# Mixing output in 512 and 64 columns at once, six zero products in front, and another order of VectorE's work

### What does this kernel compute?

```python
# attention, B, H, S, D = 4, 8, 576, 64
q_d = q.reshape(B, H, Sd, factor, D).mean(axis=3)      # k_d, v_d alike; Sd = 144
out_up = np.repeat(sm_attn(q_d, k_d, v_d), 4, axis=2)
scores = np.where(np.abs(pos[:, None] - pos[None, :]) < 4, scale * (q @ k^T), -1e9)
x = out_up + softmax(scores) @ v                       # as (batch, seq, 512)
# mixing and first network, U: (576, 32), V: (32, 576)
h = x.transpose(0, 2, 1) @ U @ V
u = x + h.transpose(0, 2, 1)
x = u + np.maximum(u @ w_ch1, 0.0) @ w_ch2
# second network
h = np.maximum(x @ w_in, 0.0)
gate = sigmoid(conv3(h, conv_w))
out = (h * gate) @ w_out
```

### What does the change do?

For the first 13 of the 16 pairs the mixing output is made in 512 columns (the whole of bank 4) and 64 columns (a free piece of bank 6), one product right after the other; the second one waits no longer for an addition, and the attention product that writes bank 6 waits for the addition of the 64 columns. The last three pairs keep their halves of 288. VectorE adds both parts one after the other, in rounds 4 and 5 behind the subtraction of the maxima and later ahead of it. Its pooling of q and k in rounds 2 to 4 comes between the two steps of the sums, so ahead of `guards` and `reciprocals`. The mask products of a round no longer wait for q and k. The zero products ahead of the first round are six in place of nine.

```diff
+        LAST = NP - 3
+        def u_cols(n):
+            return ((0, 512), (512, SEQ)) if n < LAST else ((0, TN), (TN, SEQ))
         def u_ps(n, s):
+            if n < LAST:
+                return ps[:, 4, :] if s == 0 else ps[:, 6, D_AT + GH:D_AT + GH + SEQ - 512]
             return ps[:, 6 if (n, s) in ((NP - 3, 1), (NP - 2, 0), (NP - 1, 0)) else 4, 0:TN]
@@ local_scores
-                pe.wait_ge(qk_loaded[r], 16 * (n // RING + 1))
                 if n >= 1:
                     pe.wait_ge(lsub_ready, n)
                 for h in range(2):
                     t.matmul(sl[:, h, :, :], idb[:], mask[:], start=True, stop=False, skip_group_check=True)
+                pe.wait_ge(qk_loaded[r], 16 * (n // RING + 1))
@@ local_output
+                if n >= 3:
+                    pe.wait_ge(u_stored, 2 * (n - 3) + 2)
@@ mix_up
-                pe.wait_ge(zlo_ready, n + 1)
-                pe.wait_ge(vm_made, 2)
-                if n < NP - 3:
+                if s == 0 or n >= LAST:
+                    pe.wait_ge(zlo_ready, n + 1)
+                if n == 0:
+                    pe.wait_ge(vm_made, 2)
+                if n < LAST:
                     if s == 0:
                         pe.wait_ge(plt_ready, n + 4)
-                    else:
-                        pe.wait_ge(u_stored, 2 * n + 1)
...
-                t.matmul(u_ps(n, s), z4[:, n % 2, :], vm4[:, s * TN:(s + 1) * TN], start=True,
-                         stop=True).then_inc(u_ready, 1)
+                cols = slice(*u_cols(n)[s])
+                t.matmul(u_ps(n, s), z4[:, n % 2, :], vm4[:, cols], start=True, stop=True).then_inc(u_ready, 1)
@@ TensorE's order
-            keep_busy(9)
+            keep_busy(6)
...
                     mix_up(n - 5, 0)
+                    mix_up(n - 5, 1)
...
-                if n >= 5:
-                    mix_up(n - 5, 1)
@@ VectorE: guarded_sums cut into local_sums and guards
-            def guarded_sums(n):
+            def local_sums(n):
                 dve.wait_ge(lexp_ready, n + 1)
                 v.tensor_reduce(sums..., AX_X, ALU.add).then_inc(lsum_ready, 1)
+            def guards(n):
                 dve.wait_ge(lsum_ready, n + 1)
...
@@ VectorE's order
+                if n in (4, 5):
+                    less_maxima(n)
                 if n >= 5:
                     add_mix(n - 5, 0)
-                if n == 4:
-                    less_maxima(n)
+                    add_mix(n - 5, 1)
                 if n >= 4:
                     residual_z(n - 4)
-                if n < NP and n != 4:
+                if n < 4 or 6 <= n < NP:
                     less_maxima(n)
...
                     pooled_maxima(n)
-                if n >= 5:
-                    add_mix(n - 5, 1)
                 if n < NP:
-                    guarded_sums(n)
+                    local_sums(n)
+                if n < 5 and n + 1 not in EARLY:
+                    pool_qk(n + 1)
+                if n < NP:
+                    guards(n)
...
                     reciprocals(n)
-                    if n + 1 not in EARLY:
-                        pool_qk(n + 1)
```

More of the change, by code:

```diff
@@ L1018, in add_mix @@
                 dve.wait_ge(u_ready, 2 * n + s + 1)
-                at = n // PAIRS * XB + s * TN
-                tok = xt[:, n % PAIRS, at:at + TN]
+                at = n // PAIRS * XB
+                tok = xt[:, n % PAIRS, at + u_cols(n)[s][0]:at + u_cols(n)[s][1]]
                 v.tensor_tensor(tok, u_ps(n, s), tok, ALU.add).then_inc(u_stored, 1)
```

### What did one profiled run look like?

How to read it: one execution, slowest core, us unless ns; L and a number is a source line. 1 busy time by engine, 2 the same in 40 slices (tenths; PEclk the granted TensorE clock), 3 DMA queues, 4 the chain that set the end, 5 groups by cost and what they waited for, 6 DMA issues and landing times.

```text
span 726.5 us, 12383 instructions
## 1 busy us (share of the span) xinstructions
PE 717.5 (99%) x5035; PEld 632.7 (87%) x5038; DVE 296.6 (41%) x534; ACT 232.9 (32%) x531; POOL 174.9 (24%) x246
## 2 busy tenths in 40 slices
PE   8899999999999999999999999999999999999998
PEld 4788888988888888888888888888888888888887
DVE  6899984211221122111221122111393756649291
ACT  4677763111201121011210120101282735537270
POOL 7889879960000000000000004343100000000000
PEclk9999999999999999999999999999999999999999
DMA  9866524540000000000000001210001000010101
GB/s 352 282 211 232 214 84 112 137 115 1 1 0 1 1 0 1 1 1 0 1 1 0 1 1 48 68 45 15 0 1 43 10 27 27 1 52 2 53 0 53
DMA packets 17191, 39.87 MB, mean 55 GB/s; under 512 B 2032, under 2 KB 4592, under 8 KB 17136
## 3 DMA queue, kind: packets, MB, share of 16 engines
q1 hardware_dynamic: 17136, 39.09, 16.4%
HBM read 34.35 MB, written 4.72 MB: 54 GB/s over the span
## 4 chain that ended last, share of the span: by engine, by line
PE 98%; DVE 1%; issue 1%; ACT 0%
PE ps L496 28%; PE ps L498 28%; PE ps L497 28%; PE ps L605 3%; PE ps L561 2%; PE ps L512 1%; PE ps L525 1%; PE ps L591 1%; PE ps L665 1%; PE ps L535 1%; PE ps L627 1%; PE ps L572 1%; PE ps L544 1%; PE ps L506 1%; PE ps L577 1%
## 5 line engine op out<-in xcount | busy, mean ns | idle before, releaser
L1034 DVE SCALAR_TENSOR_TENSOR h_lo<-ps,h_hi 128x462 fp32r<-128x462 f32 (+1 forms) x80 | 51.1, 639 | 314.7 <-ACT h_hi L844 314.7
L844 ACT ACTIVATE h_hi<-ps 128x462 fp32r<-128x462 f32 (+1 forms) x80 | 44.5, 557 | 336.8 <-PE ps L498 336.8
L496 PE MATMUL ps<-x_hi,wa_a 128*128 128x462 f32 (+1 forms) x320 | 119.6, 374 | 0.0
L497 PE MATMUL ps<-x_lo,wa_a 128*128 128x462 f32 (+1 forms) x320 | 119.4, 373 | 0.0
L498 PE MATMUL ps<-h_hi,wb 128*128 128x462 f32 (+1 forms) x320 | 119.2, 373 | 0.0
L498 PE MATMUL ps<-x_hi,wa_a 128*128 128x462 f32 (+1 forms) x320 | 119.2, 372 | 0.0
L496 PE MATMUL ps<-h_hi,wb 128*128 128x462 f32 (+1 forms) x320 | 119.1, 372 | 0.0
L497 PE MATMUL ps<-h_lo,wb 128*128 128x462 f32 (+1 forms) x320 | 118.6, 371 | 0.0
L439 POOL CAST wa_a<-stage 128x512 fp32r<-128x512 f32 x16 | 9.8, 614 | 296.1 <-PE ps L498 296.1
L496 PEld LDWEIGHTS ps<-x_hi,wa_a 128*128 128x128 f32 x320 | 60.4, 189 | 7.1
L497 PEld LDWEIGHTS ps<-x_lo,wa_a 128*128 128x128 f32 x320 | 60.5, 189 | 6.8
(11 more groups left out here) (104 smaller groups left out, 1040.1 us busy)
## 6 DMA issues: line engine op xcount, KB each, us to landing
stage<-w_slots SPq DMA_DIRECT2D x48, 256.0 KB, 2.7
qk<-qk_t SPq DMA_DIRECT2D x16, 586.0 KB, 4.7
vg<-v_grp SPq DMA_DIRECT2D x16, 384.0 KB, 5.7
vw<-v_win SPq DMA_DIRECT2D x16, 320.0 KB, 3.0
out_t<-ostage SPq DMA_DIRECT2D x12, 231.0 KB, 2.0
out_t<-ostage SPq DMA_DIRECT2D x4, 230.5 KB, 2.0
out_t<-ostage SPq DMA_DIRECT2D x4, 230.0 KB, 2.1
um<-u_mix SPq DMA_DIRECT2D x1, 320.0 KB, 8.3
```

The source lines that it names most:

```text
L496: t.matmul(dst, w_lo, a_hi, start=start, stop=False)
L497: t.matmul(dst, w_hi, a_lo, start=False, stop=False)
L844: a.activation(h_hi[:, m % 4, 0:TILES[tile]], h_ps(m, TILES[tile]), ACT.Relu).then_inc(hhi_ready, 1)
L1034: v.scalar_tensor_tensor(h_lo[:, m % 4, 0:w], h_ps(m, w), 0.0, h_hi[:, m % 4, 0:w].bitcast(F32), ALU.max, ALU.subtract).then_inc(hlo_ready, 1)
```

### What were the times without the change?

| | before |
|---|---|
| median of 3 runs | 728.84 us (728.42 to 729.76) |
| the profiled execution | 728.35 us, span 726.5 us |
| PE busy | 717.5 us (99%) |
| VectorE (DVE) busy | 296.6 us (41%) |
| ScalarE (ACT) busy | 232.9 us (32%) |
| GpSimd (POOL) busy | 174.9 us (24%) |
| chain that ended last, by engine | PE 98%, DVE 1%, issue 1% |

### Faster or slower?

About level: a run takes 0.46% more time than it did.

The changed kernel takes 731.42 us (730.73 to 732.57) against 728.39 us of the kernel before (medians of six runs each, the three of the table above among the latter): a ratio of 1.0046, 95% interval 1.0035 to 1.0056. It is slower by 3 us, where 2.3 us faster had been forecast. The profiled spans are 728.9 and 726.5 us.

A forecast was written before the change was run, and what follows sets the result against it. The prediction took VectorE to bound the attention front, coupled in a loop with a nearly full TensorE. Gains of 1.2 (coupling), 0.7 (start) and 0.4 us (VectorE's order) sum to 2.3 us: 726.5 us, range 724.2 to 728.9.

The forecast's parts named there:

- The start: Before the first maxima: three zero products fewer (1.34 us), masks and scores earlier but in the slow phase; 0.7 us gained.
- VectorE's order in the first rounds: First rounds: VectorE's new order hides the 0.31 us wait before one reciprocal; 0.4 us gained in all.
- sets the pace: Front's steady stretch: VectorE, busy 9.87 us of 10 and issuing back to back, sets the pace; TensorE nearly as full.
- the 2.4 us of the upper end: Steady pairs: most that cutting the coupling could gain over twelve pairs; the estimate was 1.2 us, the lower end nothing.
- VectorE's work hardly changes: Mixing additions: columns stay 576 per pair, two 0.45 us additions become a longer and a shorter one.
- What goes is the coupling: Steady pairs: transposes no longer wait for the second addition, VectorE meets finished products; 0.1 us per pair, 1.2 over twelve.
- The old loop: Steady pairs: TensorE's token transposes follow VectorE's second mixing addition; the next first addition waits 0.21 us for TensorE.
- The route to the slower side: Later reciprocals and longer slow phase stall GpSimd's normalisation and first pairs about 2 us: 730.4 us; chance of slower 0.05.

### Why was the prediction wrong?

The main cause: the change moved the second mixing addition from between VectorE's pooled maxima and its sums to a place ahead of the subtraction of the maxima. There it had cost nothing, because it ran while ScalarE made the exponentials that the sums wait for and the pooled output that the store waits for. Ahead of the subtraction it delays ScalarE's start, and behind the subtraction VectorE now waits. From the start of the subtraction to the start of the store it is 2.83 us with the addition in this stretch and without it; the rest of the round grew from 3.73 to 4.05 us. The steady rounds went from 6.57 to 6.88 us. With the old halves put back and the rest of the change kept, the rounds were 6.56 us and the kernel took 726.47 us, 0.26% less than the kernel before, where the changed kernel takes 731.42 us, 0.46% more.

- **The start, 0.7 us forecast from three zero products fewer:** right in mechanism, 0.86 us measured at the first maxima. The six zero products took 2.74 us, and the forty score products met the slow phase and took 1.24 us. In the six further kernels with this start these score products took 0.78 to 1.34 us, so the gain at the first maxima lies between 0.77 and 1.24 us.
- **VectorE's order in the first rounds, 0.4 us forecast:** about right. The lead grew from 0.86 us to 1.41 us by round 5, so 0.55 us. The further kernels, which differ only from round 5 on, began that round 0.64 to 1.42 us earlier than the kernel before. So the two terms together, 1.1 us, are borne out, and how they share the gain is not shown.
- **VectorE "sets the pace" in the steady rounds:** no more than TensorE did. In the kernel before, each of the two is busy 6.46 us of the round of 6.56 us, and the profile's chain from 85 to 105 us holds TensorE's products alone, with 0.08 to 0.10 us a round ahead of the token transposes. By these rows some 0.1 us a round could be won at most (an estimate), so the 1.2 us over twelve pairs asked for all of it, and the 2.4 us of the upper end were not there.
- **"VectorE's work hardly changes":** true of its own work and no ground for the forecast. The first addition took 0.46 us and the second, in the overlap, some 0.37 us more; the two together now take 0.82 us. What changed was what ScalarE could do meanwhile.
- **"What goes is the coupling", 1.2 us gained over twelve pairs:** this is the step that failed. The old loop was in fact cut: the token transposes no longer wait for an addition. But the prediction took a saturated VectorE to be free in its order, and left out the loop from VectorE's subtraction through ScalarE to VectorE's store. From the maxima of round 5 to those of round 15 the kernel lost 2.86 us, and 0.98 us more up to the last additions.
- **The route to the slower side:** it was foreseen as a stall of GpSimd and of the first pairs, ending at 730.4 us. That the time came near it is chance: the first rounds gained, and the loss came in the steady rounds, which that route left unchanged.

That ScalarE's time between subtraction and store is what binds was tested from two sides, both on the changed kernel with its 512-column addition moved behind the remainder of z, whose rounds are 6.88 us as well (728.97 us in all). With this addition moved on to between the pooled maxima and the sums the rounds fell to 6.69 us and the time to 728.07 us; the token transposes then wait 0.40 us for it again, which fits the 0.12 us still missing to 6.57. With ScalarE's copy of the pooled output moved ahead of its pooled exponentials, and nothing else, the rounds fell to 6.79 us and the time to 728.34 us.

The most visible new wait was not the cause in these rounds. TensorE stood idle 0.4 to 0.6 us a round for the remainder of z; with the 512-column addition moved behind that remainder this idle time was gone and the rounds were still 6.88 us. In the last two rounds of mixing, with TensorE full of dense products, the same wait did count: from the maxima of round 15 to the last additions the changed kernel needs 29.20 us, the kernel with the moved addition 27.67, the kernel with the old halves 28.23.

The Trainium skill (Perfetto Trace Analysis, Optimization Strategy) advises to take the engine in question, find the gaps between its slices and ask what it waits for there. On VectorE the trace bears this out: its gaps of 0.14 us ahead of the sums and 0.10 us ahead of the store end where ScalarE's exponentials (98.77 us) and its copy (99.92 us) end. TensorE's gaps are longer, and they were not what set the length of the steady rounds.

What stays open: the rounds 5 and 6 take 14.76 us together in the changed kernel, 14.13 in the kernel before, 13.99 with the halves put back and 13.86 with the long addition between the pooled maxima and the sums. So the moved addition costs time there too, but which wait costs how much in these two rounds no run isolates. Nor was a kernel run with two halves of 288 columns, both ahead of the subtraction, which would part the order of the additions from the division into 512 and 64 columns.

### What carries over to other kernels?

When an engine is full, its order is still not free: before an operation is moved, look at what another engine does while it runs, and whether the next operation in line can start without it. Work that sits between a producer's start and the consumer of its result fills a wait; moved ahead of the producer's input it delays the producer, and the wait opens behind it. And a filler has to fit: 1.2 us of pooling put into a wait of 0.14 us, ahead of the store, made rounds of 7.49 us.

### What did the runs show of the hardware?

The first zero products ran at half speed while the granted clock in the profile's rows stands at 1.00 from the start. In the changed kernel six took 2.74 us (0.46 us each) from 1.75 us on, and eight took 1.90 us (0.24 us each) from 6.77 us on. By their durations the first ones ran at the lower of the clock's two levels, 1.2 GHz, after 1.75 us in which TensorE was idle, so the column cannot be read alone there. When the speed rose differs between traces: the forty score products behind the zero products took 0.78 us in one kernel and 1.34 us in another with the same start. The Trainium skill (TensorE: Matmul & The Clock Gate, Wait — 56ns, not 53.3ns?) gives 426.7 ns for a product of 512 columns at the lower level and 215.7 ns at the higher; the trace agrees in the ratio, 0.46 to 0.24.
